# Attention stage: logits summed and expert chosen one token tile later, choice behind the masks, first weights converted eight tiles sooner

### What is the reference?

```python
# B=8, H=8, S=576, D=64; 4608 tokens of 512; 8 experts of 1024
rel = pos[:, None] - pos[None, :]
Dmat = np.where(rel >= 0, gamma[:, None, None] ** rel[None, :, :], 0.0)
x = ((scale * q @ k.T) * Dmat) @ v          # per batch and head, then heads side by side
logits = x @ w_gate + modality_bias[modality_id]
e_idx = np.argmax(logits, axis=1)           # the expert of each token
probs = softmax(logits); gate_w = probs[n, e_idx]
out[e_idx == e] = gate_w * (relu(x @ w1[e]) @ w2[e])
y = relu(out @ w_in) ** 2 @ w_out           # 512 -> 2048 -> 512
```

### What was edited?

For tiles up to `LATE` = 32, the logits of t-2 are summed behind the scores of tile t, and the expert of t-2 is chosen behind the masks of tile t, ahead of the queries of t+1; ranks and place are then those of t-3. From tile 32 on the order is that of before, and tile 32 does both. `logits`, `neg_max` and `onehot` get two buffers, the scattered rows and places get four (`ROWS`) in place of three, and GpSimd scatters t-5 in place of t-4. The exponentials of t-2 come before the output copies of t. The splitting of the first expert's weights goes to tiles 10 to 17 and 19 to 26, and its loads are counted on two semaphores.

```diff
 # VectorE
-            def route_a(t):
+            def add_bias(t):
                 dve.wait_ge(logits_done, t + 1)
-                if t > 0:
-                    dve.wait_ge(exp_done, t)
-                    dve.wait_ge(route_step, step_count(t, 1) - 1)
-                dve.tensor_tensor(logits[:], ps_route[:, 2 * P:2 * P + EXPERTS],
+                if t > 1:
+                    dve.wait_ge(exp_done, t - 1)
+                dve.tensor_tensor(logits[:, t % 2, :], ps_route[:, 2 * P:2 * P + EXPERTS],
                                   bias_all[:, t, :], ALU.add).then_inc(route_step, 1)
+            def choose(t):
...
             for t in range(TILES):
-                if t >= 2:
-                    take_ranks(t - 2)
+                s = t - 3 if t <= LATE else t - 2
+                if s >= 0:
+                    take_ranks(s)
+                if 2 <= t <= LATE:
+                    add_bias(t - 2)
                 mask_scores(t)
+                if 2 <= t <= LATE:
+                    choose(t - 2)
...
                     queries_t(t + 1)
...
-                if t >= 2:
-                    own_place(t - 2)
-                    place_row(t - 2)
-                    gate_row(t - 2)
+                if t == LATE + 1:
+                    place_row(t - 3)
+                    gate_row(t - 3)
+                if s >= 0:
+                    own_place(s)
+                    place_row(s)
+                    gate_row(s)
...
-                if t // PAIR >= PAIRS - 2 and t % PAIR < KF:
-                    first_piece_low(t % PAIR + (t // PAIR - (PAIRS - 2)) * KF)
-                if t > 0:
-                    route_a(t - 1)
+                if PAIR < t <= 3 * PAIR and (t - 1) % PAIR < KF:
+                    first_piece_low((t - 1) % PAIR + ((t - 1) // PAIR - 1) * KF)
+                if t == LATE:
+                    take_ranks(t - 2)
+                if t >= LATE:
+                    add_bias(t - 1)
+                    choose(t - 1)
+                if t == LATE:
+                    own_place(t - 2)
+                    dve.wait_ge(route_step, step_count(t - 2, 9))
 # TensorE
             def gate_logits(t):
...
-                elif t < TILES - 1:
+                elif LATE <= t < TILES - 1:
                     pe.wait_ge(route_step, step_count(t - 1, 8))
                 else:
                     pe.wait_ge(route_step, step_count(t - 1, 1))
...
-                if t > 0 and n > 0:
+                if t >= LATE and n > 0:
                     add_logits(t - 1)
+                if t == LATE:
+                    ranks(t - 2)
                 if n > 0:
...
-                if t > 0 and n == 0:
+                if t >= LATE and n == 0:
                     add_logits(t - 1)
...
                 scores(t)
-                if t >= 2:
-                    ranks(t - 2)
+                if 2 <= t <= LATE:
+                    add_logits(t - 2)
+                if t >= 3:
+                    ranks(t - 3 if t <= LATE else t - 2)
 # ScalarE
                 if t > 0:
                     logit_parts(t - 1)
...
+                if PAIR < t <= 3 * PAIR and (t - 1) % PAIR < KF:
+                    first_piece_high((t - 1) % PAIR + ((t - 1) // PAIR - 1) * KF)
+                if 2 <= t <= LATE:
+                    softmax_sum(t - 2)
                 x_columns(t)
                 if t % PAIR < PAIR - 1:
                     next_state(t)
-                if 0 < t < TILES - 1:
+                if LATE < t < TILES - 1:
                     softmax_sum(t - 1)
 # GpSimd
                 scale_k(t)
-                if t >= 4:
+                if t >= 5:
+                    scatter(t - 5)
+                if t == TILES - 1:
                     scatter(t - 4)
```

More of the change, by code:

```diff
@@ L43 @@
 RING = 3
+ROWS = 4
+LATE = 32
 IN_RING = 5
@@ L135, in routed_network @@
         mod_bias_sb = sb("mod_bias_sb", [P, 2, EXPERTS])
-        bias0 = sb("bias0", [P, TILES, EXPERTS])
         bias_all = sb("bias_all", [P, TILES, EXPERTS])
@@ L139, in routed_network @@
         iota_f = sb("iota_f", [P, SLOTS])
-        logits = sb("logits", [P, EXPERTS])
+        logits = sb("logits", [P, 2, EXPERTS])
         pick = sb("pick", [P, EXPERTS])
@@ L146, in routed_network @@
         chosen = sb("chosen", [P, 1])
-        neg_max = sb("neg_max", [P, 1])
+        neg_max = sb("neg_max", [P, 2])
         probs_e = sb("probs_e", [P, EXPERTS])
         sum_all = sb("sum_all", [P, TILES])
-        onehot = sb("onehot", [P, P], BF16)
+        onehot = sb("onehot", [P, 2, P], BF16)
         place8 = sb("place8", [P, EXPERTS])
@@ L153, in routed_network @@
         place_f = sb("place_f", [P, 1])
-        place_i = sb("place_i", [P, RING, 1], I32)
+        place_i = sb("place_i", [P, ROWS, 1], I32)
         region = sb("region", [P, EXPERTS])
@@ L193, in routed_network @@
         k_t = [at(f"k_t{r}", 40 + 2 * r, [P, HP, P]) for r in range(T_RING)]
+        bias0 = at("bias0", 60, [P, TILES, EXPERTS])
         scores_sb = at("scores_sb", 44, [P, 2, HP, P])
@@ L197, in routed_network @@
         xt_a = at("xt_a", 52, [P, KD, P])
-        x_row = [at(f"x_row{r}", 128 + 2.0625 * r, [P, ROW]) for r in range(RING)]
+        x_row = [at(f"x_row{r}", kib, [P, ROW]) for r, kib in enumerate((128, 130.0625, 132.125, 54))]
         decay_t = at("decay_t", 134.1875, [P, HP, SEQ])
@@ L272, in routed_network @@
         rank_done = sem("rank_done")
-        scattered = [sem(f"scattered{r}") for r in range(RING)]
+        scattered = [sem(f"scattered{r}") for r in range(ROWS)]
         scatters_begun, y_begun, w_begun = sem("scatters_begun"), sem("y_begun"), sem("w_begun")
         first_known, first_step = sem("first_known"), sem("first_step")
-        first_loaded = sem("first_loaded")
+        first_loaded = [sem(f"first_loaded{n}") for n in range(2)]
         first_h, first_l = sem("first_h"), sem("first_l")
@@ L314, in routed_network @@
         ROUTE = ROUTE_A + ROUTE_B
-        POOL_SETUP, SETUP, ZEROED = 9 + KD, 11, RING + 2
-        STEP_ORDER = [(t, k) for t in range(TILES - 2) for k in range(ROUTE)]
-        STEP_ORDER += [(TILES - 2, k) for k in range(9)] + [(TILES - 1, k) for k in range(6)]
+        POOL_SETUP, SETUP, ZEROED = 9 + KD, 11, ROWS + 2
+        STEP_ORDER = []
+        for t in range(TILES):
+            s = t - 3 if t <= LATE else t - 2
+            if s >= 0:
+                STEP_ORDER += [(s, 6), (s, 7)]
+            if 2 <= t <= LATE:
+                STEP_ORDER += [(t - 2, k) for k in range(ROUTE_A)]
+            if t == LATE + 1:
+                STEP_ORDER += [(t - 3, k) for k in range(9, ROUTE)]
+            if s >= 0:
+                STEP_ORDER += [(s, k) for k in range(8, ROUTE)]
+            if t == LATE:
+                STEP_ORDER += [(t - 2, 6), (t - 2, 7)]
+            if t >= LATE:
+                STEP_ORDER += [(t - 1, k) for k in range(ROUTE_A)]
+            if t == LATE:
+                STEP_ORDER += [(t - 2, 8)]
+        STEP_ORDER += [(TILES - 2, k) for k in range(6, 9)] + [(TILES - 1, k) for k in range(6)]
         STEP_ORDER += [(TILES - 2, k) for k in range(9, ROUTE)]
@@ L377, in load_tile, with load_piece @@
                                      src[2 * g + b, s0:s0 + rows]).then_inc(arrived[r], 16)
-            def load_piece(to, source):
-                sp.dma_start(to, source).then_inc(first_loaded, 16)
+            def load_piece(n, to, source):
+                if n >= 2:
+                    sp.wait_ge(first_loaded[n % 2], 16 * (n // 2))
+                sp.dma_start(to, source).then_inc(first_loaded[n % 2], 16)
             for t in range(PAIR):
@@ L389, in _ @@
                 if g == 1 and n < KF:
-                    load_piece(w1_raw[:, n // 2, n % 2 * 512:(n % 2 + 1) * 512],
+                    load_piece(n, w1_raw[:, n // 2, n % 2 * 512:(n % 2 + 1) * 512],
                                w1_v[first_expert, :, n // 2, n % 2 * 512:(n % 2 + 1) * 512])
                 if g == 2 and n < KF:
-                    if n == 0:
-                        sp.wait_ge(first_loaded, 16 * KF)
-                    load_piece(w2_raw[:, n, :], w2_v[first_expert, :, n, :])
+                    load_piece(KF + n, w2_raw[:, n, :], w2_v[first_expert, :, n, :])
             def pad_row(d):
@@ L414, in _ @@
             with sp.If(placed >= filled):
-                for r in range(RING):
-                    sp.wait_ge(scattered[r], 16 * len(range(r, COUNTED, RING)))
+                for r in range(ROWS):
+                    sp.wait_ge(scattered[r], 16 * len(range(r, COUNTED, ROWS)))
                 load_first_x(0)
@@ L423, in _ @@
             pad_rows_at = [pad_row(d) for d in range(1, EXPERTS // 2)]
-            for r in range(RING):
-                sp.wait_ge(scattered[r], 16 * (TILES // RING))
+            for r in range(ROWS):
+                sp.wait_ge(scattered[r], 16 * (TILES // ROWS))
             sp.wait_ge(pads_stored, 16)
@@ L553, in scatter @@
             def scatter(t):
-                r = t % RING
+                r = t % ROWS
```

(92 more changed lines are left out.)

### What did one profiled run look like?

How to read it: one execution, slowest core, us unless ns; L and a number is a source line. 1 busy time by engine, 2 the same in 40 slices (tenths; PEclk the granted TensorE clock), 3 DMA queues, 4 the chain that set the end, 5 groups by cost and what they waited for, 6 DMA issues and landing times.

```text
span 1455.2 us, 29113 instructions
## 1 busy us (share of the span) xinstructions
PE 1434.5 (99%) x10215; PEld 1251.5 (86%) x10216; DVE 838.9 (58%) x1906; ACT 535.7 (37%) x1077; POOL 121.3 (8%) x139
## 2 busy tenths in 40 slices
PE   8999989999999999999999999999999999999999
PEld 7888877888888888887889999999999999999997
DVE  6778884433252223354886575756657576575754
ACT  4445542211231111133454343433434343443433
POOL 4433321000010000000000000000000000000000
PEclk9999999999999999999999999999999999999999
DMA  8999826111141111113313131221312113131211
GB/s 197 242 244 234 205 107 217 44 44 44 44 159 44 44 44 44 44 37 128 85 57 109 52 109 50 69 86 46 114 46 96 63 52 109 44 109 52 77 55 59
DMA packets 169793, 134.67 MB, mean 93 GB/s; under 512 B 119148, under 2 KB 127504, under 8 KB 169680
## 3 DMA queue, kind: packets, MB, share of 16 engines
q1 hardware_dynamic: 160848, 105.33, 25.7%
q0 software_dynamic: 7952, 27.68, 5.0%
q10 hardware_dynamic: 880, 0.14, 0.1%
HBM read 102.26 MB, written 30.85 MB: 91 GB/s over the span
## 4 chain that ended last, share of the span: by engine, by line
PE 97%; DVE 1%; issue 1%; SPq 1%; DMA 0%; ACT 0%; ACTq 0%; DVEq 0%
PE bank L1452 89%; PE bank L1673 2%; PE bank L1476 1%; PE bank L1468 1%; PE bank L1641 1%; PE bank L1498 1%; PE bank L1715 1%; SPq L400 0%; PE bank L1459 0%; SPq L404 0%; DMA x_in<-x_sorted 0%; DVE scores_sb L1019 0%; DVE onehot L978 0%; DMA x_sorted<-pad_rows 0%; PE bank L1807 0%
## 5 line engine op out<-in xcount | busy, mean ns | idle before, releaser
L1452 PEld LDWEIGHTS bank<-xs,w_up 128*128 128x128 f32 x3048 | 382.8, 191 | 13.3 <-DVE u_sb L1322 1.5
L1452 PE MATMUL bank<-xs,w_up 128*128 128x256 f32 x3048 | 389.3, 283 | 1.3 <-issue 1.0
L1452 PE MATMUL bank<-wout_h,sq_h 128*128 128x512 f32 x576 | 226.4, 393 | 0.0
L1452 PE MATMUL bank<-wout_l,sq_h 128*128 128x512 f32 x576 | 225.7, 392 | 0.0
L1452 PE MATMUL bank<-wout_h,sq_l 128*128 128x512 f32 x576 | 224.3, 389 | 0.0
L1338 DVE TENSOR_TENSOR sq_l<-sq,sq_h 128x512 fp32r<-128x512 f32 x144 | 99.5, 691 | 128.4 <-ACT sq_h L832 127.1
L832 ACT ACTIVATE sq_h<-sq 128x512 fp32r<-128x512 f32 x144 | 91.0, 632 | 138.9 <-DVE sq L1350 136.6
L1282 DVE TENSOR_TENSOR wout_l<-wout_raw,wout_h 128x512 fp32r<-128x512 f32 x144 | 99.4, 690 | 71.7 <-ACT wout_h L800 71.2
L1452 PEld LDWEIGHTS bank<-wout_h,sq_l 128*128 128x128 f32 x576 | 108.2, 188 | 23.5
L1452 PEld LDWEIGHTS bank<-wout_h,sq_h 128*128 128x128 f32 x576 | 108.7, 189 | 18.6
L1452 PEld LDWEIGHTS bank<-wout_l,sq_h 128*128 128x128 f32 x576 | 108.7, 189 | 17.2
(11 more groups left out here) (224 smaller groups left out, 1979.2 us busy)
## 6 DMA issues: line engine op xcount, KB each, us to landing
wout_raw<-in_moe_w_out SPq DMA_DIRECT2D x144, 256.0 KB, 2.6
x_in<-x_sorted SPq DMA_DIRECT2D x37, 260.0 KB, 2.7
y_in<-y_rows SPq DMA_DIRECT2D x36, 256.0 KB, 4.1
out<-y_in SPq DMA_DIRECT2D x36, 256.0 KB, 2.3
qkv<-in_k SPq DMA_DIRECT2D x32, 256.0 KB, 3.2
qkv<-in_q SPq DMA_DIRECT2D x32, 256.0 KB
qkv<-in_v SPq DMA_DIRECT2D x32, 256.0 KB
w_raw<-in_moe_w POOLq DMA_DIRECT2D x4, 2048.0 KB, 10.4
```

The source lines that it names most:

```text
L1452: return nc.tensor.matmul(*args, skip_group_check=True, **kw)
```

### How long did it take before?

| | |
|---|---|
| time, median of 3 | 1453.97 us (1453.96 to 1454.05) |
| profiled execution | 1456.77 us |
| its span | 1455.2 us |
| granted TensorE clock | 0.999 |
| TensorE matmuls busy | 1434.5 us (99%) |
| VectorE busy | 838.9 us (58%) |
| ScalarE busy | 535.7 us (37%) |
| GpSimd busy | 121.3 us (8%) |
| 20 to 200 us | TensorE waits 1.7 us in all, VectorE is 78% busy |

### What was predicted before the run?

The prediction took TensorE to set the pace in the attention stage. From 1453.97 us it took 0.9 for one-hot waits, added 0.4 for late queries and 0.6 for tile 32: 1454.1 us; predicted 1454.0, range 1450.0 to 1457.0.

### Faster or slower?

The edit hardly moved the run time (-0.29%).

| | before | after |
|---|---|---|
| time, median | 1454.27 us (1453.96 to 1456.57, 11 runs) | 1450.79 us (1448.86 to 1451.95, 11 runs) |
| ratio, 95% interval | | 0.9971 (0.9962 to 0.998) |
| profiled execution, its span | 1456.77, 1455.2 us | 1451.95, 1450.4 us |
| scores of tile 2 to scores of tile 32 | 159.43 us | 156.34 us |
| scores of tile 32 to scores of tile 35 | 16.17 us | 16.71 us |

The account below looks back on a forecast made before the run.

Parts of the forecast that it names:

- The prediction's own way to a faster kernel: Attention stage, TensorE: the idle ahead of the two logit matmuls really saved, giving 1449 us; faster by over 0.2%: chance 0.21.
- the break before the logits: TensorE idle in the middle of the outputs, 5.8 us over 34 tiles; looks like a saving, but none was counted.
- The step that failed: TensorE's moved logit matmuls: idle returns before the state's part, that before ranks goes to the logits; nothing counted as saved.
- the break before ranks: TensorE idle between scores and ranks; claimed to go to the logits moved in there, so no saving.
- The waits for the one-hot vector: TensorE between 20 and 200 us: four waits, 0.9 us, claimed to go as onehot gets almost a token tile more.
- The price on VectorE: Choosing the expert now precedes the next queries, adding 0.94 us; just in time in short tiles, 0.4 us allowed for eight.
- The feared late chain and stretched one-hot operation: GpSimd stretches onehot or chain starts later: queries 0.2 us late in some 30 tiles, 1460 us; slower by over 0.2%: 0.18.
- The switch back at tile 32: At tile 32 a second choice and rank update go into one tile, an estimated 0.6 us more.
- The moved weight conversions: Splitting the first expert's weights moves among tiles where VectorE still has room; claimed no gain in time.

### Why the prediction of no change was wrong

The prediction was 1454.0 us and no change; the kernel took 1450.8 us, 0.29% less. The time lies just inside the range of 1450 to 1457 us, the direction was missed. The prediction's own way to a faster kernel, 1449 us if the break before the logits were saved, did not happen either: that break came back in full, and another one went.

**The main cause is one change of format less on TensorE in each token tile, and the prediction had counted it as nothing.** A format is the part of the array that a matmul uses. Before, the two small matmuls that sum the logits stood alone, in format 128\*128, between outputs (128\*64) and the state's part (64\*64). Now they stand between the scores and other 128\*128 work. That makes most tiles 5.30 us long in place of 5.39. With the logits alone put back into the outputs, every such tile took 5.39 us again, and the kernel 1453.95 us. That shows the place of the logits as the cause; that it acts through the format is read from the distances below, as no run changed a neighbour's format and nothing else. In the 30 tiles from 2 to 31 this is 2.7 us, the largest term.

**The step that failed** was this: the break before the logits comes back before the state's part, the break before ranks (the count of tokens per expert) goes to the logits, so "I count nothing saved". Both halves are true in the trace: the state's part now has its break of 0.17 us, and the scores are followed by 0.12 us before the logits as they were before ranks. But only breaks that the trace lists as idle were counted. There was one more change of format, from the logits to the state's part, which the list puts at 0.02 us, since the load of 0.30 us before it looks busy. It shows only in the distance from load to load: 0.32 us where another format follows, be it 64\*64 or 64\*128, and 0.14 us where ranks or transposes of the same format do. An extra matmul of that shape lengthened a tile by 0.32 us alone in the outputs and by 0.22 us beside the logits, so standing alone costs 0.10 us. The Trainium skill, in "TensorEngine Tiling (Array Packing)", section "Tiling Modes", under "Key Properties", says "Mode switching requires drain". The 0.10 us agree with that; the draining itself is not seen in a trace. Which of the same-format matmuls follows the logits is of no importance: with ranks moved ahead of them, the usual tiles took 5.29 to 5.30 us.

**The waits for the one-hot vector go: right, and somewhat larger than said.** It was 0.9 us in four waits. Tiles 6, 10, 19 and 28 of before were 0.23, 0.32, 0.32 and 0.32 us longer than others, 1.2 us. They went also in the kernel with the logits put back, which keeps the late choice. A short tile of 4.79 us lies ahead of three of them: TensorE came to ranks 0.6 us sooner, while VectorE still chose. And GpSimd seems to take part: the one-hot operation, 0.23 us in tiles 2 to 31 after the change, took 0.33 us or more in most tiles of before and then ended with GpSimd's scatter, as in this part of the timeline:

```profile
160.65 1.01 POOL L559 DMA_INDIRECT x_sorted<-x_row,place_i  x1 [2.80 <-issue]
...
161.30 0.33 DVE L978 TENSOR_SCALAR onehot<-down,chosen 128x8 bf16<-128x8 f32 x1
...
161.69 0.10 PEld L1452 LDWEIGHTS bank<-onehot,before 128*128 128x128 bf16 x1 [0.44 <-DVE onehot L978]
```

**The price on VectorE, 0.4 us for queries that come just in time: right in size.** In a short tile the queries were forecast to end 4.8 us after the scores' start, and ended after 4.60 us (148.17 to 152.77), 0.23 us before the next scores began, and TensorE's loads waited for them nine times, 1.9 us in all. But the break of 0.17 us stands there anyway. What is left is some 0.3 us, in tiles 7 to 9, and not spread over eight short tiles as was said; the trace has six short ones in this stretch. The feared late chain and stretched one-hot operation, 1460 us in all, did not come.

**The switch back at tile 32, estimated at 0.6 us: right.** Tiles 32 and 33 grew by 0.35 and 0.19 us.

**The moved weight conversions, "no gain in time": right along the stage, incomplete at its end.** With them alone put back, the tiles up to 31 stayed as they are, but the kernel took 1453.06 us: tile 33 took 7.04 us, as TensorE waited 1.6 us for the one-hot vector there. That operation began 0.39 us later than in the changed kernel and took 1.30 us in place of 0.23. The move gives nothing compared with the kernel before; it keeps the switch at tile 32 from costing 2 us more.

The sum with the measured terms is 1453.97 - 1.2 - 2.7 + 0.3 + 0.5 = 1450.9 us, against 1450.79 measured. The terms make 3.1 us, the medians of 11 runs differ by 3.5 us, and the means by 4.2 us: four of the runs of before lie some 2 us above its others and raise its mean. The profiled execution of before, 1456.77 us, lost 1.7 us to a fall of the granted clock, and all eleven runs of after have a mean granted clock of 1.000. Whether the change has a part in that is open. The profiled execution after had one more loss: in tile 12 ScalarE waited for a scatter to land before it could fill the row buffer, and the tile took 5.89 us:

```profile
78.00 0.60 ACT L666 ACTIVATE x_row<-bank 128x512 f32<-128x512 f32 x1 [2.35 <-DMA x_sorted<-x_row,place_i]
...
78.85 1.09 PE L1495 MATMUL bank<-scores_sb,qkv 128*64 128x128 f32 x16 [0.38 <-ACT x_row L666]
```

With the kernel otherwise the same, that tile took 5.30 us in the run with the old conversion tiles and 5.29 us with ranks first, so this seems to come and go; the one trace of after cannot tell how often. The start of the stage scatters too: in the seven traces the scores of tile 2 began between 19.8 and 22.7 us, which tile lengths leave out and a kernel's time does not.

### What carries over to other kernels?

Where one engine is full, count its changes of format in the order of its program, and not the idle time that a trace lists: a change can hide behind a load that looks busy, and is seen in the distance between the starts of neighbouring loads. A small matmul belongs beside others of its format, even if what it needs must then be held one step longer. When work of an engine is moved later, look at the place where the old order is taken up again: what fits in the middle of a stage may not fit there.

### What did the runs show of the hardware?

- A matmul of 128 by 8 cost 0.10 us more between two other formats than beside its own, on top of the break of 0.17 us that stands before it where it follows the outputs (128\*64). The traces show the breaks of other pairs of formats at 0.07 to 0.20 us: 0.12 us from 64\*128 to 128\*128, 0.20 us from 128\*32 to 128\*64.
- An operation of VectorE on 128 by 8 values with a bf16 result took 0.23 us in the tiles of after, mostly 0.33 us where a scatter's issue on GpSimd ended beside it, and 1.30 us beside GpSimd's scaling of keys; each of the slow ones ended within 0.05 us of GpSimd's operation. Where the issue ran on for 0.3 us or more, it took 0.23 us. The Trainium skill, "GPSIMD Engine Reference", section "Specifications", lists GpSimd's SBUF interfaces as shared with VectorE, with contention for instructions in a 2-port perf mode or with two SBUF inputs. This operation reads a tile and a column of scalars; whether that is such a case no run here shows, and none moved GpSimd's work alone.
- The granted clock fell for 5 to 15 us near a border of two stages, where TensorE waits, in six of the seven profiled executions. Its means over 5 us were 0.66 from 665 us before, 0.85 and 0.81 from 205 us with the logits put back, 0.79 and 0.87 there with the conversions put back, and 0.50, the lower of its levels of 1.2 and 2.4 GHz, from 230 us with the extra matmul beside the logits; after the change alone, with the same waits, it did not fall. At 665 us the fall cost 1.7 us, nearly half of what the change is worth. At 205 us it cost next to nothing: from the scores of tile 35 to the end it was 1254.8 us after, 1254.9 us with the logits put back and 1254.9 us with the conversions put back, as TensorE then waited for its next input 0.7 to 0.8 us less (1.9 us after, 1.1 and 1.2 us in these). What decides whether it falls stays open. Tile lengths told the kernels apart where medians hardly did.
